# Cluster scores of an attention head: eight products into four, high and low centroids side by side in the stationary columns

### Which function is being tuned?

```python
def _attn_ref(q, k, v, centroids):              # B, H, S, D = 2, 8, 768, 64; 16 centroids per head
    q_n, k_n, c_n = (x / (norm(x) + 1e-06) for x in (q, k, centroids))
    q_assign = argmax(einsum('bhsd,hcd->bhsc', q_n, c_n), axis=-1)
    k_assign = argmax(einsum('bhsd,hcd->bhsc', k_n, c_n), axis=-1)
    mask = q_assign[:, :, :, None] == k_assign[:, :, None, :]
    scores = where(mask, matmul(q, k.transpose(0, 1, 3, 2)) / sqrt(D), -1e9)
    attn = softmax(scores)
    return matmul(attn, v)
x = _attn_ref(...)      # to 1536 rows of 512
x = _moe_ref(x, ...)    # the best of 8 experts for each row, 512 -> 1024 -> 512
x = _moe2_ref(x, ...)   # 512 -> 2048 -> 512 with a quadratic step between
```

### What was edited?

The stationary operand of a cluster product becomes a slice, 128 columns wide, of a row of 14 x 16 columns that holds the high centroids and, next to them, the low ones. The same product so yields the high and the low part of 4 x 16 scores in separate rows, 128 rows in all, and four products (queries and keys, two halves of three tiles each) replace eight. The matrix `fold` has, in place of the identity, two ones in each column; a product with it goes back to token order and adds the two parts. The product with `fold` is an ordinary fp32 matmul of 128 x 64 moving columns where there was a transpose. The copy on ScalarE takes 128 partitions and not 64, `place_centroids` on GpSimd makes one copy and not four, and some set-up work on VectorE is added and reordered. The buffer `r_slot` has a new place.

```diff
--- before.py
+++ after.py
@@ -159,12 +159,13 @@
     clabel = place("clabel", [P, 2 * QT], F32, small)
     sums = place("sums", [P, 2, QT], F32, small)
     rsum = place("rsum", [P, 2, QT], F32, small)
-    cst = place("cst", [P, 2, 4, 6 * NC], F32R, small)
+    cst = place("cst", [P, 2, 14 * NC], F32R, small)
+    fold = place("fold", [P, 4, NC], F32, small)
     ct_sb = place("ct_sb", [P, GW], F32, small)
     o_t = place("o_t", [P, GW], F32, small)
 
     gates = place("gates", [P, H, 2 * E], F32, small)
-    slot_at = [small[0]]
+    slot_at = [max(small[0], late + (2 * DM + 2 * KC * P) * 4)]
     glog_h = place("glog_h", [P, QT, B, H, 2 * E], F32, small)
     normal = place("normal", [P, 2, HALF, BACK], F32, small)
     glog = place("glog", [P, QT, B, 2 * E], F32, small)
@@ -267,7 +268,7 @@
 
         cs_ps = ps[:, 7, 0:GW].rearrange("p (t n) -> p t n", n=P)[:, :, 0:4 * NC]\
             .rearrange("p t (a c) -> p t a c", c=NC)
-        ct_ps = ps[0:4 * NC, 7, 0:GW]
+        ct_ps = ps[:, 7, 0:GW]
         back_ps = ps[:, 6, 0:HALF * BACK].rearrange("p (c d) -> p c d", c=HALF)
 
         rank_ps = ps[:, 5, 0:NT * E].rearrange("p (t e) -> p t e", e=E)
@@ -433,10 +434,8 @@
                 if h >= 2:
                     pool.wait_ge(ct_done, h - 1)
                 c = slice(h % H * NC, (h % H + 1) * NC)
-                pool.tensor_copy(cst[:, u, 0, 2 * NC:3 * NC], cen_t[:, 0, c])
-                pool.tensor_copy(cst[0:D, u, 1, 2 * NC:3 * NC], cen_t[0:D, 1, c])
-                pool.tensor_copy(cst[:, u, 2, 3 * NC:4 * NC], cen_t[:, 0, c])
-                pool.tensor_copy(cst[0:D, u, 3, 3 * NC:4 * NC], cen_t[0:D, 1, c]).then_inc(cst_done, 1)
+                pool.tensor_copy(cst[:, u, 6 * NC:8 * NC].rearrange("p (j c) -> p j c", c=NC), cen_t[:, :, c])\
+                    .then_inc(cst_done, 1)
 
             def copy_queries(h, u):
 
@@ -589,7 +588,7 @@
 
             def copy_cluster_scores(h):
                 act.wait_ge(ct_done, h + 1)
-                act.activation(ct_sb[0:4 * NC], ct_ps, ACT.Copy).then_inc(ct_copied, 1)
+                act.activation(ct_sb[:], ct_ps, ACT.Copy).then_inc(ct_copied, 1)
 
             def expo(h, c, u):
 
@@ -782,6 +781,7 @@
         def _(dve):
             dve.memset(onehot[:], 0.0)
             dve.memset(qk_t[D:D + NC, :, A2:A2 + QT, :].bitcast(F32), 0.0)
+            dve.memset(cen_s[:, 3, :].bitcast(F32), 0.0)
             dve.memset(half[:], 0.5).then_inc(const_dve, 1)
             dve.wait_ge(cen_in, 16)
             dve.tensor_tensor(cen[:, 1, :], cen[:, 0, :], cen[:, 0, :], ALU.mult).then_inc(cen_d, 1)
@@ -806,15 +806,16 @@
             twice = cen_u[:].unsqueeze(1).broadcast_to([P, 2, D])
             dve.tensor_copy(cen_s[:, 0:2, :], twice).then_inc(cen_d, 1)
             dve.wait_ge(cen_d, 10)
-            dve.tensor_tensor(cen_s[:, 2:4, :], twice, cen_s[:, 0:2, :].bitcast(F32), ALU.subtract)\
+            dve.tensor_tensor(cen_s[:, 2, :], cen_u[:], cen_s[:, 0, :].bitcast(F32), ALU.subtract)\
                 .then_inc(cen_d, 1)
-            dve.memset(ct_sb[4 * NC:], 0.0)
             dve.memset(cst[:].bitcast(F32), 0.0).then_inc(cen_ev, 1)
+            dve.wait_ge(cen_tr, 1)
+            dve.tensor_copy(cen_t[:].rearrange("p j n -> p (j n)"), ps[:, 6, 0:2 * P]).then_inc(cen_ev, 1)
             dve.wait_ge(const_pool, 11)
+            by_copy = ident[:].rearrange("p (i s c) -> p i s c", s=2, c=NC)
+            dve.tensor_tensor(fold[:], by_copy[:, :, 0], by_copy[:, :, 1], ALU.add).then_inc(const_dve, 1)
             dve.tensor_tensor(back_w[:, :, 0:D], ident[:, 0:D].unsqueeze(1).broadcast_to([P, 2, D]),
                               ident[:, D:].unsqueeze(1).broadcast_to([P, 2, D]), ALU.add).then_inc(const_dve, 1)
-            dve.wait_ge(cen_tr, 1)
-            dve.tensor_copy(cen_t[:].rearrange("p j n -> p (j n)"), ps[:, 6, 0:2 * P]).then_inc(cen_ev, 1)
 
             def by_tile(ap):
                 return ap.rearrange("p (t a) c -> p t a c", a=4)
@@ -1163,18 +1164,19 @@
 
                 pe.wait_ge(opa_done, 4 * h + 4)
                 pe.wait_ge(cst_done, h + 1)
-                for a in range(2):
-                    cols = slice(2 * NC * (1 - a), 2 * NC * (1 - a) + 4 * NC)
-                    for j, (rows, t) in enumerate(((P, A1), (D + NC, A1), (P, B1), (D + NC, B1))):
-                        tiles = qk_t[0:rows, u, t + a * HALF:t + (a + 1) * HALF, :].rearrange("p t n -> p (t n)")
-                        last = mm(ct_ps, cst[0:rows, u, j, cols], tiles, start=(a == 0 and j == 0),
-                                  stop=(a == 1 and j == 3))
+                for n, t in enumerate((A1, B1, A1 + HALF, B1 + HALF)):
+                    cols = slice(2 * NC * (3 - n), 2 * NC * (3 - n) + P)
+                    last = mm(ct_ps, cst[:, u, cols], qk_t[:, u, t:t + HALF, :].rearrange("p t n -> p (t n)"),
+                              start=(n == 0), stop=(n == 3))
                 last.then_inc(ct_done, 1)
 
             def cluster_rows(h):
                 pe.wait_ge(ct_copied, h + 1)
+                if isinstance(h, int) and h == 0:
+                    pe.wait_ge(const_dve, 2)
                 for t in range(HALF):
-                    last = tr(x_ps[:, t * P:(t + 1) * P], ct_sb[:, t * P:(t + 1) * P], ident[:])
+                    last = mm(x_ps[:, t * P:t * P + 4 * NC], ct_sb[:, t * P:(t + 1) * P],
+                              fold[:].rearrange("p i c -> p (i c)"), start=True, stop=True)
                 last.then_inc(cs_done, 1)
 
             def onehots(h, free):
@@ -1238,7 +1240,7 @@
                 pe.wait_ge(ot_done, n + 1)
                 pe.wait_ge(gate_done, h + 1)
                 if first:
-                    pe.wait_ge(const_dve, 2)
+                    pe.wait_ge(const_dve, 3)
                 for c in range(HALF):
                     last = mm(back_ps[:, c, :], o_t[:, c * P:(c + 1) * P],
                               back_w[:, u, :], start=True, stop=True)
```

### What does the profiler show before the change?

One profiled execution on the slowest core, in us unless ns is written; L12 is line 12 of the kernel. 1 busy time (PEld: TensorE's weight loads), 2 busy tenths in 40 slices (PEclk: granted clock), 3 DMA queues, 4 the chain that ended last, 5 costly groups with the idle time before them and its releaser, 6 DMA issues.

```text
span 859.0 us, 13727 instructions
## 1 busy us (share of the span) xinstructions
PE 807.1 (94%) x4343; PEld 678.5 (79%) x4344; DVE 434.4 (51%) x766; ACT 397.3 (46%) x787; POOL 350.6 (41%) x390
## 2 busy tenths in 40 slices
PE   4999999999999974999999999999999999999995
PEld 3788888888888863788888888877888888888883
DVE  4677777777777786321222122224445444554442
ACT  3778888878888854422322232212223222232222
POOL 6345646355553105668965865866000100010001
PEclk9899999999999996999999999999999999999998
DMA  4323533312420208679977958865000100010001
GB/s 101 100 96 105 172 104 95 95 46 56 146 55 19 74 21 309 213 232 342 337 276 227 341 214 282 305 200 192 2 0 1 50 1 0 1 50 1 0 1 49
DMA packets 45427, 105.42 MB, mean 123 GB/s; under 512 B 5200, under 2 KB 12880, under 8 KB 44368
## 3 DMA queue, kind: packets, MB, share of 16 engines
q1 hardware_dynamic: 29584, 60.92, 21.9%
q0 software_dynamic: 15808, 44.04, 15.5%
HBM read 92.37 MB, written 6.29 MB: 115 GB/s over the span
## 4 chain that ended last, share of the span: by engine, by line
PE 82%; ACT 8%; issue 4%; DVE 3%; DMA 0%; POOL 0%; ACTq 0%; DVEq 0%; POOLq 0%
PE ps L1456 15%; PE ps L1443 15%; PE ps L1382 12%; PE ps L1402 12%; PE ps L1215 6%; PE ps L1170 3%; PE ps L1201 3%; PE ps L1231 3%; PE ps L1202 3%; PE ps L1229 3%; ACT qk_t L586 2%; PE ps L1157 2%; ACT prob L597 2%; PE ps L1392 2%; ACT p_t L623 2%
## 5 line engine op out<-in xcount | busy, mean ns | idle before, releaser
L391 POOL TENSOR_TENSOR weights<-raw_w,weights 128x2048 fp32r<-128x2048 f32 x34 | 157.2, 4626 | 53.2 <-DMA weights<-in_moe_w 36.9
L1456 PE MATMUL ps<-weights,g_t 128*128 128x512 f32 x576 | 141.2, 395 | 2.5 <-DVE g_t L1129 2.5
L1443 PE MATMUL ps<-y_t,weights 128*128 128x512 f32 x576 | 139.4, 392 | 0.0
L1456 PEld LDWEIGHTS ps<-weights,g_t 128*128 128x128 f32 x576 | 107.5, 188 | 27.1 <-DVE g_t L1129 4.2
L1443 PEld LDWEIGHTS ps<-y_t,weights 128*128 128x128 f32 x576 | 108.2, 188 | 23.7
L898 DVE TENSOR_TENSOR p_t<-ps,p_t 128x384 fp32r<-128x384 f32 x192 | 99.1, 552 | 53.7 <-ACT p_t L623 51.3
L1382 PE MATMUL ps<-weights,x_t 128*128 x456 | 111.4, 401 | 2.8 <-DVE x_t L1062 1.7
L1402 PE MATMUL ps<-weights,h_t 128*128 x456 | 109.6, 396 | 1.7 <-issue 1.7
L559 POOL DMA_INDIRECT out<-y_sb,order_u x12 | 11.7, 978 | 241.5 <-ACT y_sb L769 239.7
L1382 PEld LDWEIGHTS ps<-weights,x_t 128*128 128x128 f32 x456 | 85.8, 192 | 21.2 <-issue 3.5
L753 ACT ACTIVATE ps<-g_a,half 128x512 f32<-128x512 f32 x48 | 33.2, 692 | 149.7 <-DVE g_b L1124 149.7
(11 more groups left out here) (177 smaller groups left out, 1078.5 us busy)
## 6 DMA issues: line engine op xcount, KB each, us to landing
raw_w<-in_moe_w SPq DMA_DIRECT2D x32, 1024.0 KB, 5.9
weights<-in_moe_w POOLq DMA_DIRECT2D x28, 1024.0 KB, 9.2
qk_t<-qk_t SPq DMA_DIRECT2D x32, 192.0 KB, 2.6
raw_w<-in_moe_w_in SPq DMA_DIRECT2D x4, 1024.0 KB, 6.5
weights<-in_moe_w_in POOLq DMA_DIRECT2D x4, 1024.0 KB, 8.6
raw_w<-in_moe_w_out SPq DMA_DIRECT2D x4, 1024.0 KB, 8.6
weights<-in_moe_w_out POOLq DMA_DIRECT2D x4, 1024.0 KB, 12.1
raw<-in_q SPq DMA_DIRECT2D x16, 192.0 KB, 2.9
```

Of the source, the lines that this page charges most:

```text
L391: pool.tensor_tensor(weights[:, unit % 2, 1, c * CHUNK:(c + 1) * CHUNK], low_chunk(unit, c), high_chunk(unit, c).bitcast(F32), ALU.subtrac ...
L1443: last = mm(ps[:, 4 + n % 2, :], wi[:, a, k, f * P:(f + 1) * P], y_ts[g % 2][:, b, k, :], start=(k == 0 and j == 0), stop=(k == KC - 1 and ...
L1456: last = mm(ps[:, t, :], g_t[:, n % 2, a, t * P:(t + 1) * P], wo[:, b, f, :], start=(f == 0 and j == 0), stop=(f == FC2 - 1 and j == 2))
```

### How long did it take before?

| | us |
|---|---|
| median of 3 runs | 859.39 (858.46 to 859.72) |
| profiled execution: its own time | 861.11 |
| profiled execution: span in the trace | 859.0 |
| TensorE (PE) matmuls busy | 807.1 (94%) |
| TensorE weight loads (PEld) busy | 678.5 (79%) |
| VectorE (DVE) busy | 434.4 (51%) |
| ScalarE (ACT) busy | 397.3 (46%) |
| GpSimd (POOL) busy | 350.6 (41%) |

### What was predicted before the run?

TensorE was taken to bound the attention: 0.71 us saved less about 0.27 given back is 0.44 us per head, 7.0 us for 16 heads, so 852.4 us, within 850.0 to 856.0.

### Faster or slower?

Change in run time: -0.76%.

The changed kernel takes 853.22 us (median of 4 runs, 852.53 to 854.42), against 859.56 us before: a ratio of 0.9924 with a 95% interval of 0.9909 to 0.9939, so 6.3 us less. The forecast was 852.4 us, within 850.0 to 856.0.

The account below looks back on a forecast made before the run.

Parts of the forecast that it names:

- TensorE sets the pace, and what leaves its list leaves the time: Attention, 16 heads: TensorE matmuls busy 98 of 100 us, so work taken off its list should mostly leave the time.
- Eight products cost by their columns and not by the width of the stationary operand: Cluster products in each head: 384 columns stream at either width, so four replacing eight save 0.71 of 1.42 us.
- The way back costs 0.60 to 0.71 us and adds 0.27: Return to token order: three fp32 products replace transposes of 0.46 us, giving back 0.15 to 0.25, up to 0.30 us.
- Net 0.44 us for each of 16 heads, 7.0 us: Whole attention: 0.71 us saved less about 0.27 given back per head; all that follows shifts with the attention's end.
- The strongest way to be slower, a wait of TensorE for VectorE's last low part: Next transposes in each head: a 0.5 us wait plus full-length fold gives about 861.5 us; chance of slower 0.03.
- Shorter copies of centroids and the set-up count for nothing: Side work on GpSimd and VectorE: shorter centroid copies and set-up should give no change in time.

### Why was the prediction right, and which term was off?

The main cause of the outcome, 853.22 us after 859.56: TensorE sets the pace of the attention, and its list became shorter by four products of 384 columns for each head and longer by three pairs of a weight load and a short matmul, since each of three transposes back to token order became an ordinary fp32 product in two passes. The first is worth 0.68 us and the second costs 0.40 us of each head, so one head went from 18.39 to 18.10 us, shown by kernels that had only one of the two.

**TensorE sets the pace, and what leaves its list leaves the time: right.** From 100 to 200 us its matmuls were busy 97.97 us before and 97.54 us after. With the four products alone and the transposes kept, one head took 17.71 us, 0.68 less than before, of 0.71 us taken off the chain. ScalarE had idled 1.46 us before its copy and idled 0.74 us afterwards.

**Eight products cost by their columns and not by the width of the stationary operand: right.** These are the groups of cluster products from 60 to 280 us, by shape, in the kernel before and in the changed one (stationary partitions and columns after the names, then busy us, mean ns of one, and idle time before):

```profile
L1170 PEld LDWEIGHTS ps<-qk_t,cst 128*64 128x64 f32 x48 | 6.6, 136 | 1.4
...
L1170 PE MATMUL ps<-qk_t,cst 128*64 128x384 f32 x48 | 16.3, 339 | 0.0
```

```profile
L1169 PEld LDWEIGHTS ps<-qk_t,cst 128*128 128x128 f32 x52 | 9.3, 188 | 0.0
...
L1169 PE MATMUL ps<-qk_t,cst 128*128 128x384 f32 x52 | 11.3, 338 | 0.0
```

A load of 128 columns is recorded with 188 ns and one of 64 with 136, yet a matmul keeps its 338 ns and the pace its 0.18 us, because the load runs beside the matmul before it. The Trainium skill, in "TensorE: Matmul & The Clock Gate", section "LDWEIGHTS (loading the stationary operand)", gives a load P / 1.2 ns for P columns. The difference of 52 ns between the two records agrees with the 53 ns that this rule makes of 64 columns; the records themselves are each about 80 ns longer than the rule.

**The way back costs 0.60 to 0.71 us and adds 0.27: this is the term that was mis-sized.** It measured 0.81 us on the chain, 0.35 more than the transposes, and added 0.40 us to each head when it alone was put into the kernel before. Its price had been scaled from an output product of six passes with 80 moving columns, 0.71 us, that stands behind no wait worth naming (0.7 us before 144 loads). For the loads alone that price was right: the six follow one another every 0.11 us and take 0.67 us, within 0.60 to 0.71. What was left out is the wait of the first of them for ScalarE's copy of the scores. It was 0.15 us inside the old 0.46 us, and it stayed, with 0.16 us. So a price without it was compared with one that held it; the forecast named such a wait, but only as one that might go away. Counted alike, three loads in 0.28 us became six in 0.67 us, which is the 0.39 to 0.40 us that a head measures. The estimate should have been 6 x 0.11 = 0.66 us plus the wait of 0.16 us.

The moving columns have no part in it in the steady part: with 128 of them and not 64 the changed kernel took 853.18 us, and one head 18.09. What costs is that an ordinary fp32 product is two pairs of weight load and matmul where a transpose is one. With both operands in fp32r, so in one pair for each tile, one head took 17.75 us and the kernel 849.19 us. By the rule of the Trainium skill named above ("TensorE: Matmul & The Clock Gate", section "LDWEIGHTS (loading the stationary operand)"), an estimate for a load of 128 columns is 107 ns. The trace agrees, with 0.11 us from load to load.

**Net 0.44 us for each of 16 heads, 7.0 us: close to the measured 6.3 us, and in part by luck.** In the two profiled executions, whose spans of 859.0 and 852.0 us are 7.0 us apart, the steady part gave 0.29 us for a head, 4.05 us for 14 heads, where 6.16 was counted. The first two heads gave 1.75 us where 0.88 was counted, 1.38 of it in the first, and 1.25 us came behind the attention, where none was counted. In the chain of the kernel before and of the changed one, the first head's products, its way back, VectorE's last step for its clusters and its first scores:

```profile
11.68 2.82 PE ps L1170 x8
...
15.78 0.49 PE ps L1177 x3
...
18.20 0.79 DVE onehot L839
...
21.73 0.69 PE ps L1201
```

```profile
11.44 1.65 PE ps L1169 x4
...
14.37 1.00 PE ps L1178 x6
...
17.30 0.39 DVE onehot L840
...
20.35 0.69 PE ps L1203
```

One product takes 0.35 to 0.41 us here, twice its later price, so the four that went were worth 1.17 us; the way back cost 0.51 us more. The score products that follow go at 0.32 us each, where the granted clock reads 0.50 (1.2 GHz), and later at 0.18 us, where it reads 1.00 (2.4 GHz). This is the stretch in the kernel before (us, busy PE, PEld, DVE, ACT, POOL, granted clock, DMA share, GB/s):

```profile
22.00:24.00 2.00, 2.00 (x7) 2.00 (x8) 0.58 (x1) 0.98 (x1) 0.56 (x1) 0.50 0.00 0
```

The products start 0.24 us earlier, and they do so too (at 11.42 us) with the old order of the set-up put back. That points to the shorter zeroing of buffers on VectorE, 0.43 us in place of 0.38 and 0.70, which no run has alone. Another 0.40 us are VectorE's `one_hot`: before, it ran 0.79 us while GpSimd made its high part of the values; in all kernels with the four products it took 0.37 to 0.40 us, also where GpSimd made four copies of centroids. The cause was not tested.

The other 1.2 us of the two spans came behind the attention: 0.6 to 0.7 in the gather of rows by DMA, and 0.6 from the granted clock. Neither belongs to the change as far as a run shows: the gather took 3.54 to 4.23 us over the seven profiles, and 4.03 us in the changed kernel with twice the moving columns in the way back. Soon after the attention TensorE's clock falls from 2.4 to 1.2 GHz for a while; in the kernel before it does so between 320 and 325 us, where TensorE is busy 1.19 us of 5. These are the stretches in which it falls before, and in which it comes back, before and after (columns as above):

```profile
320.00:325.00 5.00, 1.19 (x25) 0.89 (x25) 4.39 (x17) 0.58 (x3) 0.00 (x0) 0.82 0.74 206
325.00:330.00 5.00, 0.84 (x12) 0.55 (x12) 4.40 (x15) 3.02 (x2) 1.05 (x1) 0.50 1.01 403
...
340.00:345.00 5.00, 5.00 (x38) 4.06 (x37) 1.45 (x1) 1.74 (x4) 4.15 (x4) 0.98 0.72 251
```

```profile
330.00:335.00 5.00, 5.00 (x18) 3.95 (x18) 4.63 (x11) 1.89 (x2) 4.08 (x4) 0.75 1.00 371
```

A mean of 0.98 over 5 us is 0.2 us at 0.50 and the rest at 1.00, and a mean of 0.75 is 2.5 us at 0.50. So before, the clock was back 0.2 us after 340, 4.2 us into the first expert products; after, 2.5 us after 330, 3.0 us into them. The same 24 products so took 7.74 and 7.13 us: 1.2 us less of the low clock are worth the 0.6 us. In the kernel with the four products and the transposes kept, the attention ended 7.3 us before that of the changed kernel, but these 24 products took 8.60 us, since the low clock reached further into them:

```profile
322.36 8.60 PE ps L1383 x24
```

So 1.5 us of what that kernel had won was given back there, and the two profiled executions are 5.8 us apart. The medians, 848.93 and 853.22 us, are only 4.3 us apart, where 14 steady heads alone would give 5.5. Why stays open, as the other executions have no trace.

**The strongest way to be slower, a wait of TensorE for VectorE's last low part: it didn't open.** The distance between the two grew from 0.05 to 0.25 us, because the transposes that wait for that part come behind the longer way back too. From 60 to 280 us their loads waited 4.1 us for VectorE in both kernels. The 861.5 us that was put on this rival doesn't come out of its terms either: 0.71 less 0.30 less 0.5 us loses 0.09 us in each of 16 heads, 1.4 us, so it would be 860.8 us.

**Shorter copies of centroids and the set-up count for nothing: right in the steady part, 0.24 us off at the start.** With four copies for each head and the old order of the set-up put back, one head took 18.08 us. The total of 854.41 us (852.23 to 856.43) doesn't tell a difference of 1 us from none. The buffer `r_slot` in its new place is written in three steps of 0.70 us, as before.

### What carries over to other kernels?

Where TensorE is busy 98% of a stretch, count its instructions and price each kind from the trace: a product of 384 columns cost 0.18 us at either stationary width, and an fp32 product of few columns cost its two weight loads of 0.11 us. A transpose replaced by an ordinary fp32 product doubles the loads; whether it pays depends on what it removes, here four products (0.68 us) against three extra pairs (0.40 us). Price a product with or without the wait ahead of it, but the old and the new one alike. Don't scale a short product by its moving columns before the trace has shown that they set its price. Look at the start, too: the first head paid twice the steady price for each product.

### What did the runs show of the hardware that was not expected?

- Twice the moving columns, 128 and not 64, in six fp32 passes with 128 stationary columns changed the time of a head by 0.01 us (18.10 to 18.09). In the first head, at half the pace, the same six passes took 1.29 us and not 1.00.
- TensorE's pace at the very start isn't the same in all runs. The first four cluster products took 1.65 us in the profile of the changed kernel and 0.99 us in that of the kernel with four copies of centroids for each head and the old order of the set-up, and the third head of the latter started its cluster products 1.4 us earlier (41.15 against 42.54 us) though its later heads were as long. What decides that stays open; the granted clock of the kernel before reads 1.00 from 12 to 16 us, where its products follow one another at half the later pace. With twice the moving columns in the way back it read 1.00 from 20 to 24 us too, though the score products took 0.32 us each, so at the start the granted clock alone doesn't tell the pace.
- The stretch at 1.2 GHz that follows the attention isn't bound to the work: it ended 4.2 us into the first expert products before and 3.0 us after, and a gain ahead of it arrived changed by up to 1.5 us. With only the moving columns in the way back doubled, these first 24 expert products took 7.26 us, and with four copies of centroids and the old order of the set-up 7.73, against 7.13 us in the changed kernel.
